# Activations of two MLPs kept in the PSUM bank of their input product

**Profile.** How to read it: one execution, slowest core, us unless ns; L and a number is a source line. 1 busy time by engine, 2 the same in 40 slices (tenths; PEclk the granted TensorE clock), 3 DMA queues, 4 the chain that set the end, 5 groups by cost and what they waited for, 6 DMA issues and landing times.

```text
span 646.4 us, 9899 instructions
## 1 busy us (share of the span) xinstructions
PE 621.5 (96%) x3504; PEld 588.5 (91%) x3504; DVE 475.2 (74%) x992; ACT 339.0 (52%) x838; POOL 209.1 (32%) x217
## 2 busy tenths in 40 slices
PE   5878999999999999999999997999999999999997
PEld 4777999999999999999999986899999999999995
DVE  3667665666566545655466499999999999999995
ACT  4677554343333434332233375667766676557664
POOL 4545993000000000000133366555444434444431
PEclk9889899999999999999999999999999999999999
DMA  8879941122202220101234400000000010001001
GB/s 177 198 153 266 262 94 33 28 59 61 50 12 49 49 48 15 35 2 33 85 114 128 130 34 1 1 1 17 33 1 1 2 50 1 2 1 49 1 1 49
DMA packets 82209, 37.55 MB, mean 58 GB/s; under 512 B 59760, under 2 KB 76144, under 8 KB 81776
## 3 DMA queue, kind: packets, MB, share of 16 engines
q1 hardware_dynamic: 82160, 36.92, 22.8%
HBM read 32.58 MB, written 3.15 MB: 55 GB/s over the span
## 4 chain that ended last, share of the span: by engine, by line
PE 82%; SPq 8%; DVE 7%; DMA 1%; issue 1%; ACT 0%
PE acc L858 13%; PE acc L860 13%; PE acc L859 12%; PE hid L858 9%; PE hid L860 9%; PE hid L859 9%; PE att L858 3%; PE att L860 3%; PE att L859 3%; SPq L255 3%; PE att L847 2%; PE att L826 2%; PE att L794 1%; DMA k_raw<-in_k_dram 1%; DVE poly L773 1%; DVE g_lo L745 1%
## 5 line engine op out<-in xcount | busy, mean ns | idle before, releaser
L858 PE MATMUL hid<-x_hi,w_in_hi 128*128 128x384 f32 x384 | 130.7, 340 | 0.7 <-DVE x_lo L690 0.7
L859 PE MATMUL hid<-x_lo,w_in_hi 128*128 128x384 f32 x384 | 129.5, 337 | 0.0
L860 PE MATMUL hid<-x_hi,w_in_lo 128*128 128x384 f32 x384 | 129.5, 337 | 0.0
L435 POOL TENSOR_TENSOR w_out_lo<-w_out_raw,w_out_hi 128x512 fp32r<-128x512 f32 x32 | 43.8, 1368 | 248.4 <-ACT w_out_hi L463 248.4
L453 POOL TENSOR_SCALAR qpart<-habs,ab 128x384 f32<-128x384 f32 x64 | 52.0, 813 | 138.3 <-ACT poly L608 137.1
L858 PE MATMUL acc<-g_hi,w_out_hi 128*128 128x384 f32 x256 | 91.1, 356 | 0.0
L706 DVE TENSOR_TENSOR g_lo<-g_full,g_hi 128x384 fp32r<-128x384 f32 x64 | 44.4, 694 | 62.1 <-ACT g_hi L463 62.1
L860 PE MATMUL acc<-g_hi,w_out_lo 128*128 128x384 f32 x256 | 87.1, 340 | 0.0
L859 PE MATMUL acc<-g_lo,w_out_hi 128*128 128x384 f32 x256 | 87.0, 340 | 0.0
L858 PE MATMUL acc<-w_out_hi,g_hi 128*128 128x512 f32 x192 | 76.1, 396 | 5.8 <-DVE g_lo L745 5.8
L860 PE MATMUL acc<-w_out_hi,g_lo 128*128 128x512 f32 x192 | 76.1, 396 | 0.0
(11 more groups left out here) (127 smaller groups left out, 1249.8 us busy)
## 6 DMA issues: line engine op xcount, KB each, us to landing
w_in_raw<-in_moe_w_in_dram SPq DMA_DIRECT2D x32, 256.0 KB, 4.2
w_out_raw<-in_moe_w_out_dram SPq DMA_DIRECT2D x16, 512.0 KB, 4.0
vw<-in_v_dram SPq DMA_DIRECT2D x32, 120.0 KB, 3.3
q_raw<-in_q_dram SPq DMA_DIRECT2D x32, 96.0 KB, 2.7
vs_raw<-in_v_dram SPq DMA_DIRECT2D x4, 768.0 KB, 7.1
out_dram<-out_sb SPq DMA_DIRECT2D x12, 256.0 KB, 2.0
k_raw<-in_k_dram SPq DMA_DIRECT2D x16, 104.0 KB
k_raw<-in_k_dram SPq DMA_DIRECT2D x16, 100.0 KB
```

The source lines that it names most:

```text
L435: pool.tensor_tensor(w_out_lo[:, f, :], w_out_raw[:, f, :], w_out_hi[f][:, :].bitcast(F32), ALU.subtract).then_inc(pool_w_out, 1)
L858: pe.matmul(dst, lhs[0], rhs[0], start=start, stop=False)
L859: pe.matmul(dst, lhs[0], rhs[1], start=False, stop=False)
L860: return pe.matmul(dst, lhs[1], rhs[0], start=False, stop=stop)
```

**Timings so far.**

| | before |
|---|---|
| median of 3 runs | 648.05 us (647.16 to 648.88) |
| the profiled execution's own time | 648.21 us |
| its span | 646.4 us |
| TensorE matmul busy | 621.5 us (96%) |
| VectorE busy | 475.2 us (74%) |
| ScalarE busy | 339.0 us (52%) |
| GpSimd busy | 209.1 us (32%) |
| chain that ended last | PE 82%, SPq 8%, DVE 7%, DMA 1%, issue 1% |

**Computes.**

```python
def _moe_ref(x, w_in, w_out, alpha):          # first MLP, d_ff = 2048
    h = x @ w_in
    g = np.maximum(h, 0.0) + alpha * np.minimum(h, 0.0)
    return (g @ w_out).astype(np.float32)

def _moe2_ref(x, w_in, w_out, a, b):          # second MLP, d_ff = 2048
    h = x @ w_in
    h2 = h * h
    h3 = h2 * h
    P = a[0] + a[1] * h + a[2] * h2 + a[3] * h3
    Q = 1.0 + np.abs(b[0]) * np.abs(h) + np.abs(b[1]) * h2
    g = P / (Q + 1e-06)
    return (g @ w_out).astype(np.float32)
```

**Change tried.** Second MLP: `Exp` writes the reciprocal into the bank of the input product instead of an SBUF tile. The second Newton operation writes the refined reciprocal there, and the last one writes g there; `g_hi` and `g_lo` are then read from the bank, and no longer from `poly`. The first MLP's activation `max(h, 0) + alpha * min(h, 0)` is written back into its bank as well, and only the negative part stays in SBUF. The waits follow: an input product waits for `g_lo` (`dve_g`, `dve_g2`) of the step that had its bank before, where it waited for the last reader of h. ScalarE reuses a slot of `poly` as soon as g has been formed (`dve_gf`), and waits for `dve_c2` before `Exp`.

```diff
--- before.py
+++ after.py
@@ -129,7 +129,7 @@
     nmax = place("nmax", [P, 2, UNITS])
     pden = place("pden", [P, 2, UNITS])
     prec = place("prec", [P, 2, UNITS])
-    g_full = place("g_full", [P, CH])
+    g_neg = place("g_neg", [P, CH])
     g1_hi = place("g1_hi", [P, R1, CH], F32R)
     g1_lo = place("g1_lo", [P, R1, CH], F32R)
     first_mlp_end = top
@@ -138,7 +138,7 @@
     poly = place("poly", [P, R3, CH])
     habs = place("habs", [P, 2, CH])
     qpart = place("qpart", [P, 2, CH])
-    recip = place("recip", [P, 2, CH])
+    logq = place("logq", [P, 2, CH])
     newton = place("newton", [P, 2, CH])
     g2_hi = place("g2_hi", [P, R2, CH], F32R)
     g2_lo = place("g2_lo", [P, R2, CH], F32R)
@@ -566,7 +566,7 @@
 
             def g1_high(i):
                 act.wait_ge(dve_h, i + 1)
-                copy(g1_hi[:, i % R1, :], g_full[:, :]).then_inc(act_g, 1)
+                copy(g1_hi[:, i % R1, :], hid[i % 2][:, 0:CH]).then_inc(act_g, 1)
 
             for i in range(STEPS):
                 c, f = i // FT, i % FT
@@ -595,14 +595,14 @@
                 act.wait_ge(dve_gf, e + 1)
                 if e >= R2:
                     act.wait_ge(pe_o2, e - R2 + 1)
-                copy(g2_hi[:, e % R2, :], poly[:, e % R3, :]).then_inc(act_g2, 1)
+                copy(g2_hi[:, e % R2, :], hid2[e % 4][:, 0:CH]).then_inc(act_g2, 1)
 
             for i in range(STEPS + 2):
                 n, f = i // FT, i % FT
                 if i < STEPS:
                     act.wait_ge(pe_h2, i + 1)
                     if i >= R3:
-                        act.wait_ge(dve_g2, i - R3 + 1)
+                        act.wait_ge(dve_gf, i - R3 + 1)
                     hb = hid2[i % 4][:, 0:CH]
                     act.activation(habs[:, i % 2, :], hb, ACT.Abs)
                     act.activation(poly[:, i % R3, :], hb, ACT.Identity, scale=ab[:, 3:4], bias=ab[:, 2:3]).then_inc(act_b, 1)
@@ -614,9 +614,10 @@
 
                     e = i - 1
                     act.wait_ge(pool_q, e + 1)
-                    act.activation(recip[:, e % 2, :], qpart[:, e % 2, :], ACT.Ln, bias=one_eps[:, 0:1]).then_inc(act_ln, 1)
+                    act.activation(logq[:, e % 2, :], qpart[:, e % 2, :], ACT.Ln, bias=one_eps[:, 0:1]).then_inc(act_ln, 1)
                     act.wait_ge(act_ln, e + 1)
-                    act.activation(recip[:, e % 2, :], recip[:, e % 2, :], ACT.Exp, scale=-1.0).then_inc(act_recip, 1)
+                    act.wait_ge(dve_c2, e + 1)
+                    act.activation(hid2[e % 4][:, 0:CH], logq[:, e % 2, :], ACT.Exp, scale=-1.0).then_inc(act_recip, 1)
                 if i >= STEPS:
                     high(i - 2)
                 if 3 <= i < 3 + LW:
@@ -703,7 +704,7 @@
 
             def g1_low(i):
                 dve.wait_ge(act_g, i + 1)
-                dve.tensor_tensor(g1_lo[:, i % R1, :], g_full[:, :], g1_hi[:, i % R1, :].bitcast(F32),
+                dve.tensor_tensor(g1_lo[:, i % R1, :], hid[i % 2][:, 0:CH], g1_hi[:, i % R1, :].bitcast(F32),
                                   ALU.subtract).then_inc(dve_g, 1)
 
             def chunk_low(c):
@@ -723,13 +724,12 @@
                 c, f = i // FT, i % FT
                 if i:
                     g1_low(i - 1)
-                    dve.wait_ge(dve_g, i)
 
                 dve.wait_ge(pe_h, i + 1)
                 hb = hid[i % 2][:, 0:CH]
-                dve.tensor_scalar(g_full[:, :], hb, 0.0, prelu_alpha[:, f:f + 1], ALU.min, ALU.mult).then_inc(dve_m, 1)
+                dve.tensor_scalar(g_neg[:, :], hb, 0.0, prelu_alpha[:, f:f + 1], ALU.min, ALU.mult).then_inc(dve_m, 1)
                 dve.wait_ge(dve_m, i + 1)
-                dve.scalar_tensor_tensor(out=g_full[:, :], in0=hb, scalar=0.0, in1=g_full[:, :],
+                dve.scalar_tensor_tensor(out=hb, in0=hb, scalar=0.0, in1=g_neg[:, :],
                                          op0=ALU.max, op1=ALU.add).then_inc(dve_h, 1)
                 slot(c + 1, f, 0)
                 if i == LAST + LAG1 - 1:
@@ -742,7 +742,7 @@
 
             def g2_low(e):
                 dve.wait_ge(act_g2, e + 1)
-                dve.tensor_tensor(g2_lo[:, e % R2, :], poly[:, e % R3, :], g2_hi[:, e % R2, :].bitcast(F32),
+                dve.tensor_tensor(g2_lo[:, e % R2, :], hid2[e % 4][:, 0:CH], g2_hi[:, e % R2, :].bitcast(F32),
                                   ALU.subtract).then_inc(dve_g2, 1)
 
             for i in range(STEPS + 2):
@@ -763,14 +763,14 @@
 
                     e = i - 1
                     dve.wait_ge(act_recip, e + 1)
-                    nw, rc = newton[:, e % 2, :], recip[:, e % 2, :]
+                    nw, rc = newton[:, e % 2, :], hid2[e % 4][:, 0:CH]
                     dve.scalar_tensor_tensor(out=nw, in0=qpart[:, e % 2, :], scalar=one_eps[:, 0:1], in1=rc,
                                              op0=ALU.add, op1=ALU.mult).then_inc(dve_t, 1)
                     dve.wait_ge(dve_t, e + 1)
-                    dve.scalar_tensor_tensor(out=nw, in0=nw, scalar=2.0, in1=rc, op0=ALU.subtract, op1=ALU.mult,
+                    dve.scalar_tensor_tensor(out=rc, in0=nw, scalar=2.0, in1=rc, op0=ALU.subtract, op1=ALU.mult,
                                              reverse0=True).then_inc(dve_u, 1)
                     dve.wait_ge(dve_u, e + 1)
-                    dve.scalar_tensor_tensor(out=poly[:, e % R3, :], in0=poly[:, e % R3, :], scalar=ab[:, 0:1], in1=nw,
+                    dve.scalar_tensor_tensor(out=rc, in0=poly[:, e % R3, :], scalar=ab[:, 0:1], in1=rc,
                                              op0=ALU.add, op1=ALU.mult).then_inc(dve_gf, 1)
                 if 3 <= i < 3 + LW:
                     split_w_in(FT - LW + i - 3)
@@ -877,7 +877,7 @@
                 if c == 0:
                     pe.wait_ge(pool_w_in, f + 1)
                 if i >= 2:
-                    pe.wait_ge(dve_h, i - 1)
+                    pe.wait_ge(dve_g, i - 1)
                 hidden(hid[i % 2], f, c % 2, pe_h, pairs)
 
             def output1(i, dims):
@@ -911,9 +911,9 @@
                 if i < 2:
                     pe.wait_ge(dve_x, 2 * JOBS)
                 elif i < 4:
-                    pe.wait_ge(dve_h, STEPS - 4 + i + 1)
+                    pe.wait_ge(dve_g, STEPS - 4 + i + 1)
                 else:
-                    pe.wait_ge(dve_c2, i - 3)
+                    pe.wait_ge(dve_g2, i - 3)
                 hidden(hid2[i % 4], f, n % 2, pe_h2)
 
             def output2(i):
```

**Effect.** Faster: a run takes 0.81% less time than it did.

| | before | after |
|---|---|---|
| median | 647.83 us (4 runs) | 642.06 us (641.40 to 642.85, 4 runs) |
| ratio, 95% interval | | 0.9919 [0.9893, 0.9945] |
| profiled execution, own time / span | 648.21 / 646.4 us | 642.14 / 640.3 us |
| VectorE busy | 475.2 us | 429.9 us |
| TensorE matmul busy | 621.5 us | 616.4 us |

What follows compares the result with a forecast made beforehand. TensorE was taken to bound the kernel, waiting for VectorE only in the second MLP's fill. There 2.8 + 1.5 - 2.1 = 2.2 us won, less 1.1 us in the first MLP: 648.05 to 647.0 us, range 644.8 to 649.3 us.

Steps and rivals of the forecast that it cites:

- TensorE bounds the kernel, and only its 5.8 us of waits for `g_lo` can be won.: Second MLP's pipeline fill: TensorE, otherwise always busy, waits 5.8 us for VectorE before the output products; only that is winnable.
- `g_lo` gets 0.46 us shorter per step, 2.8 us over six steps.: Second MLP's fill: `g_lo` falls from 1.02 to 0.56 us with one input in PSUM, 2.8 us earlier at the last stall.
- Operands moved to PSUM may escape the stretching, 1.5 us in all.: Second MLP's fill: some VectorE operations run long, such as 1.54 us at L770; operands in PSUM may avoid it, estimated 1.5 us.
- The earlier wait costs 2.1 us.: Second MLP's fill: TensorE's wait for `g_lo` moves ahead of twelve matmuls, before the input product, costing about 2.1 us.
- The first MLP loses about 1.1 us.: First MLP's start: the third hidden product now waits for `g_lo` behind an attention stage, about 1.1 us lost.

Runs made afterwards that it cites:

- the kernel with the lowest median: Kernel before with the second MLP's reciprocal and refined reciprocal in the bank, `w_out` splits at steps 8 to 14, sixth attention job's keys loaded earlier: 639.58 us.

**Why the prediction was wrong in size.**

The forecast was 647.0 us, 1.1 us won, between 644.8 and 649.3 us, with "no difference" likelier than "faster". The kernel took 642.06 us against 647.83 us, 5.8 us less. The direction and the place were right, the sizes were not.

The main cause of the outcome: in the kernel before, VectorE's operations with two SBUF inputs stood still when they began while GpSimd ran an operation that reads SBUF, and four GpSimd splits of `w_out` in the second MLP's fill (subtractions that form a weight tile's low part, 1.4 to 1.6 us each) hit the Newton operations. They also shifted GpSimd's work on the quotient onto VectorE's splits of `w_in`, which took 1.50 us three times, and 0.68 us without the four. With one operand in PSUM the Newton operations aren't held. The kernel before with those four GpSimd operations replaced by memsets, no operand moved, took 640.83 us against 647.43 us, the whole gain. With the same four moved to later steps, and all work done, it took 644.05 us against 647.41 us. The Trainium skill, page "SBUF — State Buffer", section "Who interferes with whom", says that a VectorE instruction with two SBUF inputs contends with a GpSimd instruction that reads SBUF, and not with one that only writes it. The traces agree: in the kernel before a Newton operation of 0.6 us took 1.65 us behind a split that had 1.23 us to run, and where memsets stand in for GpSimd's work one that began 0.03 us into a memset of 0.53 us took its usual 0.56 us.

Point by point:

- "TensorE bounds the kernel, and only its 5.8 us of waits for `g_lo` can be won." Right, and it explains why 45 us less of VectorE's busy time bring 5.8 us. But all five waits were put into the fill. One of 0.56 us stood in the drain, before the last output product. It went too, and was not in the sum. A wait also costs some 0.3 us until the matmuls follow closely again: the kernel before is 276.49 - 269.33 = 7.16 us longer in the second MLP than the same kernel with all of GpSimd's work there replaced by memsets, which has no wait, and its five waits are 5.8 us.
- "`g_lo` gets 0.46 us shorter per step, 2.8 us over six steps." The operation was sized right (0.55 us measured), its effect was not. Of the six `g_lo` before the fill's last wait three were held (1.02, 1.02, 0.94 us), the others took 0.55 us already, since no GpSimd operation ran when they began: 1.3 us, not 2.8. The length of one held `g_lo` was applied to all six. With g alone in the bank the kernel took 647.91 us, against 648.17 us before: nothing.
- "Operands moved to PSUM may escape the stretching, 1.5 us in all." This is the step that failed: the term was seen, sized by a guess, and came out at 6.5 us. From step 2 to the sixth `g_lo` VectorE needed 404.32 - 375.37 = 28.95 us before and 395.93 - 374.79 = 21.14 us after, 7.8 us less. Without the 1.3 us of `g_lo` that leaves 6.5 us for the hold-ups of the Newton operations and the `w_in` splits. With reciprocal and refined reciprocal alone in the bank, and g not, the kernel took 642.18 us against 648.17 us before.
- "The earlier wait costs 2.1 us." Right on its own: with that wait alone the kernel took 649.55 us against 647.21 us, and the second MLP 2.15 us more. In the changed kernel it was not to be subtracted from the gain in full. A fill ends as late as its latest `g_lo` makes it; once VectorE is 7.8 us earlier at the sixth one, only the first binds, and it costs one wait of 1.37 us, 1.6 us with the restart (270.97 - 269.33).
- "The first MLP loses about 1.1 us." No row was given for this figure. The wait came (1.8 us before the third input product in the changed kernel, 3.1 us with this half alone), the loss did not. With the first MLP's half alone the kernel took 647.63 us against 647.21 us, ratio 1.0005 [0.9986, 1.0024]. The delay is made up within the first MLP: over all traces the third input product starts at 49.3 to 51.4 us with the wait and at 47.1 to 49.1 us without, the second MLP at 364.7 to 367.9 us and at 364.0 to 367.5 us. TensorE waits for keys near 65 us anyway, and that wait was shorter in one pair of traces (2.18 us before, 1.22 us with the moved waits alone), but that this load is what absorbs it is not shown.

The sum as measured: the second MLP's 276.49 us became 270.97 us, 5.5 us less. Of these 4.7 us had been won by the 63rd of its 64 output products, in the fill, and 0.9 us came in the drain. VectorE's 7.8 us could not bring more, since the fill's waits with their restarts were 6.3 us, and 1.6 us of them stayed. The 0.6 us left between the profiled spans lie in the start-up, whose end differed by 3.0 us between traces of kernels with the same start-up code, so they are not put down to the change.

**What to carry to other kernels.**

When one engine's operations of the same form have two lengths in a timeline, lay the other engine's timeline beside it before pricing anything: a hold-up is sized by what collides in that stretch, not by one example or a mean of the stage. Moving one of two SBUF operands into PSUM frees VectorE of GpSimd's reads without doing less work, and it pays where VectorE is what the bounding engine waits for, here in about 35 us of 646. A wait moved ahead is priced against the latest arrival that remains after the change, and a wait during start-up can cost nothing: two kernels with one of 3.1 us at 50 us took 1.0005 and 0.9998 of the time before.

**What the runs showed of the hardware.**

The collision is a hold, not a sharing: in the kernel before 59 `g_lo` and seven Newton operations begin during a GpSimd operation that reads SBUF, and all of them end 0.40 to 0.42 us after it, whether it had 0.50 or 1.24 us left to run. Alone they take 0.55 to 0.62 us. GpSimd is held too. Its L453 takes 0.66 to 0.67 us when free, and took 1.06 us in the kernel before at 406.12 us, where it began 0.53 us before VectorE's L773, which reads `poly` and `newton` in SBUF, was through.

After some waits of TensorE the granted clock fell from full speed to half, 2.4 to 1.2 GHz, for some 3 us. The windows of the kernel before with TensorE's earlier wait alone (stretch; PE, PEld, DVE, ACT, POOL busy; PEclk; DMA share; GB/s):

```profile
376.00:379.00 3.00, 2.40 (x11) 2.43 (x12) 2.89 (x6) 1.82 (x5) 1.25 (x3) 0.83 0.00 0
379.00:382.00 3.00, 3.00 (x10) 2.50 (x10) 2.93 (x5) 2.79 (x6) 1.90 (x2) 0.60 0.00 0
```

The wait of 1.84 us ends at 376.6 us, and the matmuls of 512 columns that follow start every 0.43 us where they otherwise start every 0.23 us. The same happened behind the wait of 1.81 us for ScalarE at 446 us when the splits were moved to later steps, where the clock read 0.50 from 447 to 450 us. Behind the waits of 1.58 to 1.67 us of the kernel before and the 1.37 us of the kernel after it stayed at 1.00. The length of the wait alone doesn't decide it. With g alone in the bank the clock stayed at 1.00 behind a wait of 1.77 us at 391 us, in the changed kernel behind one of 1.83 us at 51 us, and in the kernel with the lowest median (639.58 us) behind one of 2.37 us at 72 us; with the four splits replaced by memsets it fell to 0.50 behind one of 1.54 us at 27 us. With TensorE's earlier wait alone the second MLP lost the 2.15 us that the moved wait explains, so the half clock in the fill seems to have cost nothing of its own, the next wait for `g_lo` being 0.80 us; behind the wait at 446 us no such wait follows until the drain.
